# A fused recurrence, dense layer and expert layer: state products woven into two passes, value scaling on GpSimd, and a new order of weight staging

### Which function is being tuned?

```python
for t in range(S):
    kt, vt, bt = (k_n[:, :, t], v[:, :, t], beta[:, :, t, None])
    y[:, :, t] = np.einsum('bhd,bhde->bhe', q[:, :, t], state)
    v_old = np.einsum('bhde,bhd->bhe', state, kt)
    state = state + bt[:, :, :, None] * np.einsum('bhd,bhe->bhde', kt, vt - v_old)
...
x = (x @ w_a) * (x @ w_b) @ w_out
...
h = np.maximum(x[mask] @ w1[e], 0.0)
out[mask] = gate_w[mask, None] * (h @ w2[e])
```

### Which lines change?

The product of the queries with the state (`qs_products`) is cut into one piece per p and u. The pieces for p = 0 stand among the matmuls of `across`, those for p = 1 among the matmuls of `second_block`, where before all 64 matmuls stood together after `second_block`. The scaling of the values (`v_scale`) goes from VectorE to GpSimd. The first six dense pieces get a buffer each (two of them in `a_u` and `a_w`), GpSimd issues ten dense loads before the first triangle instead of four, and VectorE does six low parts before the first inverse. In odd slots the pieces of expert weights stand at other places: on ScalarE pieces 4 and 5 come ahead of the last `g_split`, and piece 2 after the last `a_copy`; on VectorE piece 3 comes ahead of `norm_root` and `at_form`, and piece 4 ahead of the last `g_split`.

```diff
         def staged(i):
-            return raw_ring[i % 4]
+            return flat((a_u, a_w)[i - 4]) if i in (4, 5) else raw_ring[i if i < 4 else (i - 6) % 4]
...
-            def qs_products(c):
-                pe.wait_ge(S["kqm"], c + 1)
-                for u in range(U):
-                    e = slice(u * HD, (u + 1) * HD)
-                    for p in range(2):
-                        for h in HALF:
-                            f, o = feature_rows(p, h), output_rows(p, h)
-                            mm = pe.matmul(px[o:o + CH, p, e], queries_of(p, u, f), a_s[f:f + HD, p, e],
-                                           start=(u == 0), stop=False)
-                mm.then_inc(S["qs"], 1)
+            def qs_products(p, u):
+                e = slice(u * HD, (u + 1) * HD)
+                for h in HALF:
+                    f, o = feature_rows(p, h), output_rows(p, h)
+                    mm = pe.matmul(px[o:o + CH, p, e], queries_of(p, u, f), a_s[f:f + HD, p, e],
+                                   start=(u == 0), stop=False)
+                return mm
...
             def across(c):
                 pe.wait_ge(S["ucp"], c + 1)
                 pe.wait_ge(S["tw"], 32 * (c + 1))
+                pe.wait_ge(S["kqm"], c + 1)
...
+                    if c >= 1:
+                        qs_products(0, u)
...
             def second_block(c):
...
+                    if c >= 1:
+                        mm = qs_products(1, u)
...
                 second_block(c)
-                qs_products(c)
                 b_products(t, 1)
...
-            kk_products(0)
-            kk_products(1)
+            for c in range(AHEAD):
+                kk_products(c)
...
-            kk_products(2)
-            kk_products(3)
...
@@ ScalarE, odd_slot @@
                 hi_piece(n, 1)
+                a_copy(t, 2)
                 hi_piece(n, 2)
-                a_copy(t, 2)
                 g_split(t, 1)
-                hi_piece(n, 3)
...
                 if norm < GROUPS:
                     sqrt(norm)
+                hi_piece(n, 3)
                 hi_piece(n, 4)
+                hi_piece(n, 5)
                 g_split(t, 2)
                 if n < STEPS:
                     x_split(n)
-                hi_piece(n, 5)
...
@@ VectorE, odd_slot @@
                 g_form(t, 2)
+                lo_piece(n, 3)
                 if norm < GROUPS:
                     norm_root(norm)
                 if n // 2 + AHEAD < PAIRS:
                     at_form(n // 2 + AHEAD)
-                lo_piece(n, 3)
+                lo_piece(n, 4)
                 g_split(t, 2)
                 if n < STEPS:
                     x_split(n)
-                if n // 2 + 1 < PAIRS and n < STEPS:
-                    v_scale(n // 2 + 1)
-                lo_piece(n, 4)
-                if n < STEPS:
                     sub_part(n, NEXT)
                 lo_piece(n, 5)
...
-            for i in range(4):
+            for i in range(6):
                 lo_dense(i)
             sub_begin(0)
...
@@ GpSimd @@
+            def v_scale(c):
+                m = c // 2
+                pool.wait_ge(S["row"], 16 * (c + 1))
+                pool.wait_ge(S["nch"], m * 7 + 4)
+                v = a_row[:, :, V_AT:V_AT + KV_W].rearrange("p n (u e) -> p n u e", e=HD)
+                b = a_nrm[:, m, c % 2 * 2 * U:(c % 2 + 1) * 2 * U].rearrange("p (n u) -> p n u", n=2)
+                pool.tensor_tensor(v, v, b.unsqueeze(3).to_broadcast([P, 2, U, HD]), ALU.mult).then_inc(S["v2"], 1)
...
             pool.wait_ge(S["kk"], 2)
-            for i in range(4):
+            for i in range(10):
                 load_dense(i)
             triangle(0)
+            load_row(0)
             load_out_t(5)
             load_out_t(6)
-            load_row(0)
-            for i in range(4, 8):
-                load_dense(i)
-            for i in range(8, 12):
+            v_scale(0)
+            for i in range(10, 14):
                 load_dense(i)
             load_row(1)
-            for i in range(12, 15):
+            for i in range(14, 16):
                 load_dense(i)
             triangle(1)
-            for i in range(15, ND):
+            for i in range(16, ND):
                 load_dense(i)
```

More of the change, by code:

```diff
@@ L170, in staged, with staged_count @@
         def staged(i):
-            return raw_ring[i % 4]
+            return flat((a_u, a_w)[i - 4]) if i in (4, 5) else raw_ring[i if i < 4 else (i - 6) % 4]
+        def staged_count(i):
+            return 16 if i < 6 else 16 * ((i - 6) // 4 + 2)
         OUT_T = [flat(a_hh)[:, 0:2 * D], flat(a_kq)[:, 0:2 * D], flat(a_y), b_y[:, 0, :], flat(a_t12)[:, 0:D],
@@ L230, in build @@
         hh0 hh1 tw row v2 rq rsub u1 ucp vmm radd umm w ysmm sadd kqmm kqm ycp
-        xtr xh xl am bm acp gm gtr gh gl outmm y2sb rd0 rd1 rd2 rd3 qs
+        xtr xh xl am bm acp gm gtr gh gl outmm y2sb rd0 rd1 rd2 rd3 rd4 rd5
         lsb ost small wt0 wt1 wt2 wt3 wt4 wt5 wt6 wgm wgh wgl rch rexp rex rpe rtab grow tabmm raw0 raw1 hi lo wdone hs0 hs1 ls0 ls1 rord
@@ L237, in build @@
         s_hh = [S["hh0"], S["hh1"]]
-        s_rd = [S[f"rd{i}"] for i in range(4)]
+        s_rd = [S[f"rd{i}"] for i in range(6)]
         s_wt = [S[f"wt{i}"] for i in range(PARTS)]
@@ L544, in y_and_s @@
                 pe.wait_ge(S["w"], c + 1)
-                pe.wait_ge(S["kqm"], c + 1)
-                if c >= 1:
-                    pe.wait_ge(S["qs"], c)
                 for u in range(U):
@@ L821, in hi_dense @@
             def hi_dense(i):
-                act.wait_ge(s_rd[i % 4], 16 * (i // 4 + 1))
+                act.wait_ge(s_rd[i if i < 6 else (i - 6) % 4], staged_count(i))
                 copy(dense_piece(i, 0), staged(i).rearrange("p (b w) -> p b w", w=D)).then_inc(S["hi"], 1)
@@ L911, in odd_slot @@
                     x_split(n)
-                hi_piece(n, 5)
             square(0)
             sqrt(0)
-            for i in range(4):
+            for i in range(6):
                 hi_dense(i)
             square(1)
-            for i in range(4, 8):
+            for i in range(6, 10):
                 hi_dense(i)
@@ L925, in _ @@
             x_split(0)
-            for i in range(8, 12):
-                hi_dense(i)
+            hi_dense(10)
+            hi_dense(11)
             odd_slot(1)
@@ L1054, in _ @@
             values = a_row[:, :, V_AT:V_AT + KV_W]
[L1056 to L1061, removed]
             def r_sub(c):
@@ L1238, in _ @@
             gate_lo()
-            v_scale(0)
             kq_mask(0)
-            for i in range(4, 8):
+            for i in range(6, 10):
                 lo_dense(i)
@@ L1251, in _ @@
             x_split(0)
-            for i in range(8, 12):
-                lo_dense(i)
+            lo_dense(10)
+            lo_dense(11)
             odd_slot(1)
@@ L1443, in load_dense @@
             def load_dense(i):
-                if i >= 4:
-                    pool.wait_ge(S["lo"], i - 3)
-                pool.dma_start(staged(i), wm_in[:, dense_columns(i)]).then_inc(s_rd[i % 4], 16)
+                if i >= 6:
+                    pool.wait_ge(S["lo"], i - 5 if i < 10 else i - 3)
+                place = i if i < 6 else (i - 6) % 4
+                pool.dma_start(staged(i), wm_in[:, dense_columns(i)]).then_inc(s_rd[place], 16)
             def load_out_t(i):
+                pool.wait_ge(S["lo"], i)
                 pool.dma_start(OUT_T[i], wt_in[:, OUT_T_FIRST[i] * D:OUT_T_FIRST[i + 1] * D]).then_inc(s_wt[i], 16)
@@ L1485, in odd_slot @@
             def odd_slot(n):
-                for i in range(6):
+                c = n // 2
+                expert_piece(n, 0)
+                expert_piece(n, 1)
+                if c + 1 < PAIRS:
+                    v_scale(c + 1)
+                for i in range(2, 6):
                     expert_piece(n, i)
             pool.wait_ge(S["kk"], 2)
-            for i in range(4):
+            for i in range(10):
                 load_dense(i)
             triangle(0)
+            load_row(0)
             load_out_t(5)
             load_out_t(6)
-            load_row(0)
-            for i in range(4, 8):
-                load_dense(i)
-            for i in range(8, 12):
+            v_scale(0)
+            for i in range(10, 14):
                 load_dense(i)
             load_row(1)
-            for i in range(12, 15):
+            for i in range(14, 16):
                 load_dense(i)
             triangle(1)
-            for i in range(15, ND):
+            for i in range(16, ND):
                 load_dense(i)
+            v_scale(1)
             load_expert_piece(0)
```

### Where does the old version spend its time?

One profiled execution on the slowest core, in us unless ns is written; L12 is line 12 of the kernel. 1 busy time (PEld: TensorE's weight loads), 2 busy tenths in 40 slices (PEclk: granted clock), 3 DMA queues, 4 the chain that ended last, 5 costly groups with the idle time before them and its releaser, 6 DMA issues.

```text
span 1036.4 us, 26546 instructions
## 1 busy us (share of the span) xinstructions
PE 917.7 (89%) x10756; PEld 803.9 (78%) x10757; DVE 496.3 (48%) x1039; ACT 274.4 (26%) x505; POOL 295.7 (29%) x555
## 2 busy tenths in 40 slices
PE   1845898999999899899999999999748999999995
PEld 1834787877888687788887787989646999999995
DVE  4853776566546555465445644343472222222221
ACT  2113232222323132222223232323302222223221
POOL 0111133333233233333333333343301222222221
PEclk9998899998999899999999999999958999999998
DMA  7878357765485666856774666444557311181110
GB/s 208 308 184 254 78 187 205 225 204 189 153 210 192 183 209 189 240 169 199 195 224 129 189 206 200 150 151 137 169 174 262 128 46 38 39 287 46 38 38 24
DMA packets 149796, 172.44 MB, mean 166 GB/s; under 512 B 108975, under 2 KB 115505, under 8 KB 148160
## 3 DMA queue, kind: packets, MB, share of 16 engines
q0 software_dynamic: 31232, 115.44, 32.9%
q1 hardware_dynamic: 118464, 55.54, 20.9%
HBM read 101.74 MB, written 69.40 MB: 165 GB/s over the span
## 4 chain that ended last, share of the span: by engine, by line
PE 63%; DMA 16%; DVE 9%; issue 4%; ACT 3%; SPq 2%; POOL 2%; POOLq 1%; DVEq 0%; ACTq 0%
PE pab L564 11%; PE pab L565 10%; PE pab L566 10%; DMA work<-we_in 5%; PE pto L564 3%; PE pto L566 3%; PE pto L565 3%; DMA wbuf<-expert_split_scratch 3%; DVE work L1047 2%; PE px L499 2%; DMA inverse_out_scratch<-work 2%; DVE work L1051 2%; PE pto L610 2%; PE px L553 2%; ACT work L799 2%
## 5 line engine op out<-in xcount | busy, mean ns | idle before, releaser
L1461 POOL DMA_DIRECT2D expert_split_scratch<-work x128 | 69.2, 540 | 399.9 <-DVE work L1100 399.9
L564 PE MATMUL pab<-wbuf,x_hi 128*128 128x512 f32 x432 | 181.8, 421 | 1.3 <-DVE x_lo L1110 1.2
L565 PE MATMUL pab<-wbuf,x_hi 128*128 128x512 f32 x432 | 173.2, 401 | 0.5 <-issue 0.5
L566 PE MATMUL pab<-wbuf,x_lo 128*128 128x512 f32 x432 | 172.9, 400 | 0.0
L1100 DVE TENSOR_TENSOR work<-work 128x384 fp32r<-128x384 f32 x128 | 71.2, 557 | 141.2 <-ACT work L799 141.1
L564 PE MATMUL pto<-wbuf,g_hi 128*128 128x392 f32 x288 | 105.6, 367 | 24.6 <-issue 13.2
L566 PE MATMUL pto<-wbuf,g_lo 128*128 128x392 f32 x288 | 100.9, 350 | 0.0
L565 PE MATMUL pto<-wbuf,g_hi 128*128 128x392 f32 x288 | 100.6, 349 | 0.0
L564 PEld LDWEIGHTS pab<-wbuf,x_hi 128*128 128x128 f32 x432 | 83.1, 192 | 20.2 <-DVE x_lo L1110 1.4
L566 PEld LDWEIGHTS pab<-wbuf,x_lo 128*128 128x128 f32 x432 | 83.1, 192 | 20.0
L799 ACT ACTIVATE work<-work 128x384 fp32r<-128x384 f32 x128 | 66.2, 522 | 120.7 <-DMA work<-we_in 120.7
(11 more groups left out here) (176 smaller groups left out, 1622.7 us busy)
## 6 DMA issues: line engine op xcount, KB each, us to landing
expert_split_scratch<-work POOLq DMA_DIRECT2D x256, 192.0 KB, 3.4
work<-we_in POOLq DMA_DIRECT2D x128, 192.0 KB, 3.9
work<-a_in POOLq DMA_DIRECT2D x12, 1792.0 KB, 8.4
wbuf<-expert_split_scratch SPq DMA_DIRECT2D x24, 768.0 KB
work<-wm_in POOLq DMA_DIRECT2D x18, 384.0 KB, 6.6
work<-a_in SPq DMA_DIRECT2D x12, 512.0 KB, 5.3
inverse_in_scratch<-work SPq DMA_DIRECT2D x12, 512.0 KB, 6.6
work<-a_in SPq DMA_DIRECT2D x6, 768.0 KB, 6.7
```

The source lines that it names most:

```text
L564: pe.matmul(o, a_hi, w_hi, start=first, stop=False)
L565: pe.matmul(o, a_hi, w_lo, start=False, stop=False)
L566: return pe.matmul(o, a_lo, w_hi, start=False, stop=last)
L1461: pool.dma_start(ws_hi[e, c], s_hi[j % 2].bitcast(F32)).then_inc(s_hs[j % 2], 16)
```

### How fast was the old version?

| | |
|---|---|
| median of 3 runs | 1036.64 us (1031.38 to 1038.36) |
| the profiled execution's own time | 1038.36 us |
| its span in the trace | 1036.4 us |
| TensorE matmuls (PE) busy | 917.7 us, 89% of the span |
| VectorE (DVE) / ScalarE (ACT) / GpSimd (POOL) busy | 496.3 / 274.4 / 295.7 us |
| granted TensorE clock, mean | 0.954 of full speed |

### What happened to the run time?

The edit cost 7.9% of the run time.

The changed kernel takes 1119.83 us (median of 4 runs, 1111.82 to 1129.50) against 1035.68 us before: the ratio is 1.079, with a 95% interval of 1.071 to 1.087. It is slower by 84 us in the medians, and by 82 us by the ratio; the forecast was 1031 us. The longest of the four runs was in the chip's slower state, so the ratio and its interval are taken from the other three.

A forecast was written before the change was run, and what follows sets the result against it. In the slots TensorE was taken to bound the kernel, by its matmul costs and waits. 1036.6 - 10 (weave) - 5 (VectorE wait) + 9 (stalls) = 1031 us, range 1014 to 1049.

The forecast's parts named there:

- the surest gain: Query-state products woven among 32 x 32 matmuls on TensorE: 15 ns less each, 11 chunks of 64, about 10 us saved.
- The saving itself: Query-state products cost 32 ns standing together, as neighbours use the same array part; between other matmuls near 15 to 18 ns.
- The stall: Odd slots: piece 5 on ScalarE ahead of the last g_split stalls TensorE; 1 us average in nine slots, 9 us lost.
- way to slower: All nine slots stall 2 to 3 us, early loads delay the first inverse 5 us, VectorE waits unchanged: 1054 us.
- The gain on VectorE: Scaling off VectorE and earlier last pieces give back 5 us of TensorE's 9.9 us wait for the subtraction.
- The start: Six more early loads compete with the first inverse's transfer, but fewer remain behind the second triangle: no change.

### Why was the prediction wrong?

The main cause of the 84 us is the weave: putting matmuls on 64-row tiles between matmuls on 32 x 32 tiles makes TensorE change its tile size 29 times more in each of 11 chunks, and each change costs 0.13 us at the full clock. The weave alone, in the kernel before, took 1082.66 us, a ratio of 1.050 (1.043 to 1.056), about 51 us; with a quarter of the rounds, and so 55 additional changes instead of 319, the same matmuls cost about 8 us (4 to 12 us). The second cause is one line on ScalarE, the high part of expert piece 5 ahead of the last split of g in odd slots: the new places of the pieces alone took 1066.07 us, a ratio of 1.032, about 33 us, and with that one piece put back 1029.74 us, a ratio of 0.996. The two ratios for the weave and the new places multiplied give 1.084, within the 1.071 to 1.087 measured for the full change. Between the first output product and the last tile's copy, the trace of the changed kernel is 82 us longer: 43 us in the woven passes, 18 us in which TensorE is idle, and 21 us in which it is busy longer with the other matmuls, which are the same in both kernels, at a granted clock of 0.94 instead of 0.97.

**The weave was forecast as the surest gain, 10 us, and cost 51 us.** The step that failed was that a query-state product set between 32 x 32 matmuls would cost not much more than those do, 15 to 18 ns a record. It took the costs of two uniform passes and put them together as though nothing happened at the border. The trace before already had both sizes in the same group view, 48*64 beside 32*32, and the forecast did not count the borders: 30 in the two woven passes, where there had been one. At the full clock the two woven passes of a chunk take 7.46 us, where the three passes before took 3.62 us; with two rounds in each pass, and so 6 borders, they take 4.28 us. That is 3.84 us for 29 additional changes and 0.66 us for 5, 0.13 us each. By the times of whole runs a change comes to 0.16 us (0.14 to 0.18) and 0.15 us (0.07 to 0.23). A part of the difference to 0.13 us is the clock: in the trace of the weave alone two of the 22 passes ran at the lower level and took 5.5 us instead of 3.7 us. In that trace all passes together are 45.6 us longer, which is within the 44 to 58 us of the interval. The Trainium skill, TensorEngine Tiling (Array Packing), section Key Properties, says that changing the tiling mode, and not just the tile, drains the engine. It gives no time for it. The runs agree: the products woven among matmuls that also use 64-row tiles cost nothing (ratio 1.002, 0.999 to 1.005).

**The saving itself wasn't there.** The forecast said that the products are dear in a pass of their own because neighbours use the same part of the array, and would be cheap between others. Woven among matmuls of the same tile size, they still cost 28 ns a record instead of 32. In both places they go to two of the four 64-row tiles, and in the weave the neighbouring output products for p = 0 load the same two; the product of the keys with the state, of the same shape, goes over all four and costs 18 ns (11.5 us for 640 records). That the load of the fullest tile sets the pace fits these numbers, but no run tested it by itself.

**The stall was the right mechanism with the wrong size.** The forecast saw that piece 5 on ScalarE would hold up the last split of g until its load had landed, and took 1 us for each of nine slots, 9 us in all; the sentence on the way to slower took 2 to 3 us each. With the new places of the pieces alone the loss was 33 us, and putting piece 5 back took away 38 us. The wait for the low part of g grew from 11.3 us in 8 waits to 46.5 us in 15, and 37.1 us of that stand in the nine slots with six pieces. Two terms were too small. The load was taken to be used 3.8 us after its issue, as in the one slot sampled, which has five pieces and no piece 5. In the first four of the nine slots the last load landed 4.0, 7.0, 6.2 and 7.6 us after its issue and TensorE waited 4.4, 6.2, 5.3 and 6.8 us; in the other five it landed after 2.9 to 3.0 us and the waits were 2.3 to 3.4 us. In the kernel before the last loads of those first four slots took 4.4, 6.8, 4.0 and 7.4 us, so its trace had the long ones. And the 1 us each was an average with slack that no slot had. What the sum had no term for is the clock: TensorE stood for 5.29 us in one slot, and then ran at 1.2 GHz for a time, 0.33 us per output product instead of 0.18. With piece 5 put back, TensorE is idle for 26.1 us less in the slots and busy for 14.1 us less with the same matmuls.

**The gain on VectorE came, and was worth little.** The 9.9 us in which the first block waited for the subtraction went away, more than the 5 us forecast. But not because the scaling had gone to GpSimd: with the scaling left on VectorE and only the pieces moved it was 0.5 us. There TensorE stood at the end of the odd slots instead, which presumably gives VectorE the same time; with piece 5 put back 4.5 us of the wait returned.

**The start was even, as forecast.** The first output product starts 2.7 us later. The first inverse begins 5.9 us later (34.77 us against 28.84 us). Beside ten early dense loads instead of four, the store that its input passes through, issued at 13.6 us in both kernels, landed after 14.0 us instead of 8.0 us. The gate products now follow two more key products that waited 36.9 us for a load; against that TensorE's waits for other loads and for the inverse, 18.2 and 9.4 us before, are gone or down to 0.5 us, and the wait ahead of the first output product fell from 13.2 to 5.2 us. With the weave taken out of the full change the ratio is 1.038 (1.032 to 1.043), against 1.032 (1.029 to 1.036) for the pieces alone, so start and scaling together stay near half a per cent, within the intervals. How they divide was not run.

The strongest way to slower, 1054 us, named the stall and the start and not the weave. The range ended at 1049 us because the largest term of the loss had been entered as a gain.

### What carries over to other kernels?

Before matmuls are interleaved, write down the tile size of each neighbour: matmuls of one size could be mixed here at no cost, but every change of size cost 0.13 us here at the full clock and 0.16 us by the time of the kernel, as much as about ten records of the 32 x 32 matmuls, so keep each size in one run. Background work that waits for a transfer belongs behind the last thing in its queue that the bottleneck engine needs; work out what it does slot by slot with the landing times of the trace, not with one sample. One line out of place on ScalarE cost 3 to 4% of this kernel, and the other moves around it brought 0.4%.

### What did the runs show of the hardware that was not expected?

- A change between 32 x 32 tiles and 64-row tiles costs 0.13 us at the full clock (29 additional changes: 3.84 us a chunk; 5: 0.66 us), and 0.15 to 0.16 us by the times of whole kernels (55 changes: about 8 us; 319 changes: about 51 us).
- 48 x 48 products that alternate between two 64-row tiles cost 32 ns a record alone and 28 ns among others, while a pass of the same shapes over four tiles cost 18 ns.
- Loads of 192 KB issued by GpSimd landed after 2.6 to 7.5 us in one kernel; the last loads of the four early slots with six pieces took 4.0 to 7.6 us, those of the five late ones 2.9 to 3.0 us.
- A wait of 5.29 us was followed by output products at 0.33 us instead of 0.18 us, at a granted clock of 0.50 from 311.0 to 313.5 us. The Trainium skill, TensorE: Matmul & The Clock Gate, section What's actually happening, describes the clock as being at one of two levels, 1.2 or 2.4 GHz, set by how busy the engine has been. The two step times and the granted clock agree.
